# Attention in front of an FFT and MLPs: values taken from shared key chunks, and the work of each slot set out anew

## The chip, the core and the metric

The kernel runs on one core of a Trainium2 chip. The metric is device time in microseconds (us) from start to end of one execution, as a median of several. In the profile PE is TensorE (PEld its weight loads), DVE VectorE, ACT ScalarE, POOL GpSimd, SP SyncE; here SP issues most DMAs (SPq is its queue in the rows).

## The reference

```python
# attention: B=4 batches, H=8 heads, S=576 positions, D=64
scores = (q @ k.T) / sqrt(D)
mask = (rel >= 0) & (rel < 64)            # rel = own position - key position
attn = softmax(where(mask, scores, -1e9))
x = attn @ v                              # then (B, S, 512)
# first block
X = fft(fft(x, axis=1), axis=2)
u = x + real(X)
un = (u - mean) / sqrt(var + 1e-6)
x = u + relu(un @ w_ch1) @ w_ch2          # 512 -> 2048 -> 512
# second block
h = relu(x.T @ w_tok1) @ w_tok2           # tokens 576 -> 256 -> 576
u = x + h.T
out = u + relu(u @ w_ch1) @ w_ch2         # 512 -> 1536 -> 512
```

Each position looks at itself and the 63 positions before it, so 64 positions of one head need 127 keys.

## The kernel before

Every engine has its own program, written out by hand in a fixed order, and semaphores join them. All matrix work on attention is plain fp32; the FFT and the MLPs split each fp32 operand into a high and a low part and take three products, on lines 591, 592 and 593.

**Attention** goes over 20 tiles n: 4 batches b with NT = 5 tiles t each. Tiles t = 0, 1 hold 128 positions in order, t = 3, 4 hold 128 positions of the back half in reversed order (the FFT folds the two halves onto each other), and t = 2 holds the 65 in the middle. A tile's steps are: `transpose_qk` (L611, PE: q and k of one tile, each to a PSUM bank of its own, 2 and 3), `copy_qk` (ACT, L876 to L885), `scores` (L633, into banks 0 and 1), `softmax` (DVE: mask L1051, maximum L1054), `probs` (ACT: exponentials L891, with the row sums accumulated), `transpose_probs` (L646, into banks 2 and 3 again), `copy_probs` (ACT, L900), `values` (L659, into bank 4) and `normalise` (DVE, L1061 to L1067), which writes x into the tile xs.

`values` computes 64 positions at a time: for each head two matmuls, each with all 128 rows of its own window of keys as contraction, one into the upper 64 PSUM rows and one into the lower 64. Since the windows start at odd places (-64, 0, 64, 128, 257, 321, ...), v is loaded nine times per batch into nine tiles `v_in`, one for each window in `A_KEYS`; two of these windows stick out of the sequence and are 64 and 127 rows long (`load_v`, L331).

**The transforms** (the FFT as matrix products) of batch b run between the attention steps of batch b+1. xs is folded on DVE (`odd`, L1077 and L1079; `fold_end`, L1089) and on POOL (`even`, L501 and L503); `eo_high` (ACT, L914) and `eo_low` (DVE, L1099) split it. Then `seq` does five units (`seq_part`, 9 matmuls each) and `channels` three (15 matmuls each); `add_dft` on DVE makes tq from each (L1116, L1117) and adds it to x (L1119, L1120), and `add_mirror` and `scatter` on POOL take the mirrored half. The three PSUM banks 5 to 7 turn over among these units, and `released` makes PE wait until a bank's last reader is done.

**The loop over slots**: in slot n PE runs scores(n+1), part of the transforms of an earlier batch, transpose_probs(n), values(n-1), another part of the transforms, and transpose_qk(n+3). After the twentieth tile come the last transforms, and then the first MLP (its first product is an L591 with operands `unh,w1h`), the token MLP and the last MLP; the change leaves these as they are. POOL also splits the FFT's tables and the MLP weights into high and low parts (L482, L484).

## Time and profile before

| | |
|---|---|
| three timed runs | 1003.53, 1010.23, 1010.29 us |
| median | 1010.23 us |
| the profiled execution | 1000.11 us, its span 998.3 us |
| mean granted clock of TensorE | 0.972 |
| busy in the span: PE, DVE, ACT, POOL | 928.0, 335.3, 241.4, 171.4 us |

Busy time is the sum of an engine's instruction times; the span reaches from the first to the last instruction. A timeline row gives the start, the duration, engine and line, the output and inputs, for PE the tile of the array that the matmul uses (contraction rows * output columns), the shape and the number of records folded into the row; a fp32 matmul leaves two records. In square brackets stands the idle time of that engine just before the row, and what ended it. The times of matmuls overlap: the distance between the starts of two rows, the pitch, says what one costs.

### The profile page before, as it was taken

To read this page: it belongs to the slowest core of one execution; us is meant where nothing else is said; L and a number is where in the kernel's file an instruction comes from. 1 tells how busy PE (TensorE), PEld (TensorE's weight loads), DVE (VectorE), ACT (ScalarE), POOL (GpSimd) and SP (SyncE) were. 2 spreads that over 40 slices of the span, in tenths; PEclk is the share of its full clock that TensorE was granted. 3 is DMA by queue.
4 is the path that set the end of the run, shared out by engine and by line. 5 is a ranking of instruction groups with operands and counts; after the bars stand their busy time and mean duration, and the time that the engine had idled before them with its cause. 6 is when DMAs were issued, how large, how long until landed. Compare 5 with 4: busy or idle time off the path is not lost.

```text
span 998.3 us, 14854 instructions
## 1 busy us (share of the span) xinstructions
PE 928.0 (93%) x5744; PEld 828.5 (83%) x5744; DVE 335.3 (34%) x592; ACT 241.4 (24%) x688; POOL 171.4 (17%) x184
## 2 busy tenths in 40 slices
PE   5639798599999999999999999999999999999997
PEld 4528686589999899999999999888999999999996
DVE  2536768772422222222223222453121212121211
ACT  5717675421111111111111111221111111111110
POOL 0081513369620000000000089100000000000000
PEclk9869897899999999999999999999999999999999
DMA  9595652560110010010000344574010101010000
GB/s 204 137 232 109 159 132 58 160 209 25 48 64 1 1 63 0 0 63 0 35 29 1 116 127 148 181 252 147 1 64 1 64 0 57 6 34 29 32 1 32
DMA packets 112832, 75.39 MB, mean 76 GB/s; under 512 B 75336, under 2 KB 90376, under 8 KB 112780
## 3 DMA queue, kind: packets, MB, share of 16 engines
q1 hardware_dynamic: 112140, 72.58, 26.3%
q0 software_dynamic: 640, 2.10, 0.5%
q8 instruction: 36, 0.59, 0.3%
q14 instruction: 16, 0.13, 0.0%
HBM read 55.78 MB, written 18.88 MB: 75 GB/s over the span
## 4 chain that ended last, share of the span: by engine, by line
PE 82%; DVE 5%; SPq 5%; issue 3%; DMA 3%; ACT 1%; DVEq 0%
PE ps L591 26%; PE ps L593 25%; PE ps L592 25%; SPq L331 2%; PE ps L747 2%; PE ps L633 2%; SPq L322 1%; PE ps L611 1%; PE ps L659 1%; DMA yd<-x_out 1%; DMA k_in<-in_k 1%; DMA u_out<-yd 1%; PE ps L646 1%; DVE sc L1051 1%; DMA ubE<-u_out 1%
## 5 line engine op out<-in xcount | busy, mean ns | idle before, releaser
L1240 DVE SCALAR_TENSOR_TENSOR hl<-ps,hh 128x384 fp32r<-128x384 f32 x168 | 93.6, 557 | 451.8 <-ACT hh L981 451.8
L591 PE MATMUL ps<-unh,w1h 128*128 128x384 f32 x672 | 228.8, 341 | 0.1
L593 PE MATMUL ps<-unh,w1l 128*128 128x384 f32 x672 | 226.4, 337 | 0.0
L592 PE MATMUL ps<-unl,w1h 128*128 128x384 f32 x672 | 225.5, 336 | 0.0
L981 ACT ACTIVATE hh<-ps 128x384 fp32r<-128x384 f32 x168 | 82.7, 492 | 539.3 <-PE ps L593 539.3
L593 PE MATMUL ps<-w2h,hl 128*128 128x512 f32 x504 | 199.2, 395 | 0.0
L592 PE MATMUL ps<-w2l,hh 128*128 128x512 f32 x504 | 198.9, 395 | 0.0
L591 PE MATMUL ps<-w2h,hh 128*128 128x512 f32 x504 | 195.9, 389 | 0.0
L591 PEld LDWEIGHTS ps<-unh,w1h 128*128 128x128 f32 x672 | 126.3, 188 | 6.3 <-DVE unl L1175 0.6
L592 PEld LDWEIGHTS ps<-unl,w1h 128*128 128x128 f32 x672 | 126.3, 188 | 5.4
L593 PEld LDWEIGHTS ps<-unh,w1l 128*128 128x128 f32 x672 | 126.0, 188 | 0.0
L593 PEld LDWEIGHTS ps<-w2h,hl 128*128 128x128 f32 x504 | 94.5, 187 | 20.1
L592 PEld LDWEIGHTS ps<-w2l,hh 128*128 128x128 f32 x504 | 94.5, 187 | 16.3
L591 PEld LDWEIGHTS ps<-w2h,hh 128*128 128x128 f32 x504 | 94.7, 188 | 15.4
L482 POOL CAST w1h<-w_raw 128x512 fp32r<-128x512 f32 x28 | 17.3, 619 | 297.9 <-DMA w_raw<-in_moe_w_ch 297.8
L891 ACT ACTIVATE sc<-sc,smax 128x128 f32<-128x128 f32 (+1 forms) x160 | 62.0, 393 | 2.3 <-DVE smax L1054 2.2
L1175 DVE TENSOR_TENSOR unl<-ps,unh 128x512 fp32r<-128x512 f32 x36 | 24.9, 691 | 63.6 <-ACT unh L847 63.6
L611 PE MATMUL ps<-ident,q_in 128*128 128x128 f32 (+1 forms) x80 | 15.3, 325 | 27.7 <-issue 16.2
L847 ACT CAST unh<-ps 128x512 fp32r<-128x512 f32 x36 | 21.1, 586 | 73.9 <-PE ps L747 73.9
L591 PE MATMUL ps<-chh,yh 128*128 128x258 f32 (+5 forms) x60 | 20.2, 337 | 18.1 <-DVE tq L1117 18.1
L1051 DVE TENSOR_TENSOR sc<-ps,mask 128x1024 f32<-128x1024 f32 (+1 forms) x20 | 24.4, 1220 | 36.2 <-PE ps L633 36.1
L484 POOL TENSOR_TENSOR w1l<-w_raw,w1h 128x512 fp32r<-128x512 f32 x28 | 36.1, 1289 | 2.2
(117 smaller groups left out, 952.5 us busy)
## 6 DMA issues: line engine op xcount, KB each, us to landing
v_in<-in_v SPq DMA_DIRECT2D x28, 256.0 KB, 5.0
w_raw<-in_moe_w_ch SPq DMA_DIRECT2D x28, 256.0 KB, 4.2
xt<-x_out SPq DMA_DIRECT2D x20, 256.0 KB, 3.3
ub<-u_mid SPq DMA_DIRECT2D x6, 768.0 KB, 4.5
x_out<-ub SPq DMA_DIRECT2D x6, 768.0 KB, 3.5
q_in<-in_q SPq DMA_DIRECT2D x16, 256.0 KB, 5.0
k_in<-in_k SPq DMA_DIRECT2D x16, 256.0 KB, 5.3
w_raw<-in_moe_w_ch SPq DMA_DIRECT2D x4, 1024.0 KB, 7.1
```

The lines of the kernel that those rows point to most:

```text
L331: sp.dma_start(v_in[key][lo - key:hi - key, :].rearrange("p (h d) -> p h d", d=D), v[b, :, lo:hi, :].rearrange("h s d -> s h d")).then_inc ...
L484: pool.tensor_tensor(lo, raw, hi.bitcast(F32), ALU.subtract).then_inc(done, 1)
L591: mm(out_, lhs[0], rhs[0], start=first, stop=False)
L592: mm(out_, lhs[0], rhs[1], start=False, stop=False)
L593: return mm(out_, lhs[1], rhs[0], start=False, stop=last)
L611: last = nc.tensor.transpose(ps[:, 2 + half, P * pair:P * pair + rows], src[0:rows, t, 2 * pair:2 * pair + 2, :].rearrange("s h d -> s (h ...
L847: act.copy(unh[slot][:, :, P * s_:P * s_ + P], ps[:, bank, :].rearrange("p (a b) -> p a b", b=P))\
L891: last = act.activation(sc[0:rows, n % 2, g, :], sc[0:rows, n % 2, g, :], ACT.Exp, bias=smax[0:rows, n % 4, g:g + 1], accum_out=rsum[0:row ...
L981: act.activation(hh_[:, j % 2, :], ps[:, j % 4, 0:BLK], ACT.Relu).then_inc(m["h_hi"], 1)
L1051: tt(sc[0:rows, i, :, :], ps[0:rows, 0:2, :].rearrange("p a (g b) -> p (a g) b", b=P), m_, ALU.add)\
L1175: tt(unl[slot][:, :, P * s_:P * s_ + P], ps[:, bank, :].rearrange("p (a b) -> p a b", b=P), unh[slot][:, :, P * s_:P * s_ + P].bitcast(F32 ...
L1240: nc.vector.scalar_tensor_tensor(hl_[:, j % 2, :], ps[:, j % 4, 0:BLK], 0.0, hh_[:, j % 2, :].bitcast(F32), ALU.max, ALU.subtract)\
```

## The change

`values` gets its keys from five chunks of 128 rows per batch, shared by all tiles, in one tile `v_in` with a 65th column of ones for each head, so that the row sums come out of the same matmul and ACT no longer accumulates them. The chunk borders lie at positions 1, 129, 257, 385 and 513, with position 0 in the last row of the last chunk; the windows of `A_CHUNK` then cover either one whole chunk (for the second 64 rows of a tile) or the halves of two neighbouring chunks (for its first 64 rows, and for the middle tile). For a window in two halves `values` takes two matmuls with 64 contraction rows each: the half from array rows 0 to 63 stands in the first loop, next to the whole window of the same head, and the other half in a second loop behind a wait on a new semaphore, newer_half. For windows in swapped order `scores` reads kT with its halves swapped. q and k transposes share bank 2, probabilities are transposed into the score banks 0 and 1, and the values use banks 3 and 4. v is loaded with seven DMAs a batch instead of nine, of 128, 48, 15 and 1 rows.

The slot on PE becomes scores(n+1), values(n-1), transpose_probs(n), transpose_qk(n+4) in two parts with transform work between. `fold_end` and the adding of tq to x go from DVE to POOL; what is left on DVE is `combine`. POOL folds before it splits weights, and SP's order is set out anew.

```diff
-A_KEYS = ((-WIN, 0), (WIN, 2 * WIN), (193,), (321, 257), (449, 385))
+A_CHUNK = ((-1, 0), (1, 2), (3,), (5, 4), (7, 6))
...
-        at_kb = {-WIN: 120, 0: 122, WIN: 124, 2 * WIN: 126, 193: 128, 257: 130, 321: 132, 385: 152.5, 449: 29.5}
-        v_in = {key: sb(f"v_in{n}", [P, C], F32, at) for n, (key, at) in enumerate(at_kb.items())}
+        v_in = sb("v_in", [P, NT, H, D + 1], F32, 120)
...
-        U_BANKS = [5 + u % 3 for u in range((NU + 2 * KT) * LAST)] + [2, 3, 0, 1, 5, 6, 7, 5, 2, 6, 7]
+        U_DMAS = (16, 16, 32, 16, 16)
+        U_BANKS = [5 + u % 3 for u in range((NU + 2 * KT) * LAST)] + [2, 0, 1, 5, 6, 2, 3, 7, 5, 6, 4]
...
-                need(sp, att_ready, n - NT + 1)
-                for key in A_KEYS[t]:
-                    lo, hi = max(key, 0), min(key + P, S)
-                    sp.dma_start(v_in[key][lo - key:hi - key, :].rearrange("p (h d) -> p h d", d=D),
-                                 v[b, :, lo:hi, :].rearrange("h s d -> s h d")).then_inc(v_set[t], 16)
+                need(sp, att_ready, min(n - NT + 2, (b - 1) * NT + NT))
+                lo = P * t + 1
+                for at, rows in ((0, P),) if t < NT - 1 else ((0, 48), (48, 15)):
+                    sp.dma_start(v_in[at:at + rows, t, :, 0:D],
+                                 v[b, :, lo + at:lo + at + rows, :].rearrange("h s d -> s h d")).then_inc(v_set[t], 16)
+            def load_v_first(b):
+                need(sp, att_ready, (b - 1) * NT + 1)
+                sp.dma_start(v_in[P - 1:P, NT - 1, :, 0:D], v[b, :, 0:1, :].rearrange("h s d -> s h d")).then_inc(v_first, 16)
...
+            def fold_end(b):
+                rows, half = K_ROWS[2], C // 2 + 1
+                x = xs[b % 2][0:rows, 2, :]
+                pool.wait_ge(xs_ready, b * NT + 3)
+                need(pool, y_ready, NU * b)
+                for a, op in ((0, ALU.add), (1, ALU.subtract)):
+                    pool.tensor_tensor(eo_end[0:rows, a, 1:half - 1], x[:, 1:half - 1], x[:, C - 1:half - 1:-1], op)
+                pool.tensor_copy(eo_end[0:rows, :, 0:half:half - 1],
+                                 x[:, 0:half:half - 1].unsqueeze(1).broadcast_to([rows, 2, 2])).then_inc(end_folded, 1)
+            def add_dft(b, j):
+                rows, half = K_ROWS[j], C // 2 + 1
+                x, d = xs[b % 2][0:rows, j, :], tq[0:rows, (b * KT + j) % 2, :, :]
+                pool.wait_ge(z_read, b * KT + j + 1)
+                pool.tensor_tensor(x[:, 0:half], x[:, 0:half], d[:, 0, 0:half], ALU.add)
+                pool.tensor_tensor(x[:, half:C], x[:, half:C], d[:, 1, C // 2 - 1:0:-1], ALU.add).then_inc(u_ready, 1)
...
-            split_w1(0, NF1 // 4, NF1 // 4)
-            split_w1(1, NF1 // 4, NF1 // 4)
             pool.wait_ge(mirror_set, 16)
-            for b in range(B):
-                if b >= 1:
+            for n in range(TILES):
+                b, t = divmod(n, NT)
+                if t == 0 and b >= 1:
+                    if b >= 2:
...
+                if t == 4:
+                    fold_end(b)
+                    even(b, 1)
...
-            def transpose_qk(n):
...
+                src, done = ((q_in, q_flipped), (k_in, k_flipped))[half]
+                if half == 0:
+                    pe.wait_ge(qk_in[t], 32 * (b + 1))
+                    need(pe, k_copied, n)
+                else:
+                    need(pe, q_copied, n + 1)
...
-                pe.wait_ge(k_copied, n + 1)
+                pe.wait_ge(k_copied, n + 2 if t < 2 else n + 1)
+                need(pe, pT_copied, 2 * (n - 1))
                 need(pe, scores_masked, n)
...
             def transpose_probs(n):
                 rows = A_ROWS[n % NT]
                 pe.wait_ge(probs_ready, n + 1)
-                for half, copied in enumerate((q_copied, k_copied)):
-                    pe.wait_ge(copied, min(n + 3, TILES))
-                    if n + 3 > TILES:
-                        pe.wait_ge(pT_copied, 2 * n - 1 + half)
-                    stand_alone(pe)
+                pe.wait_ge(scores_masked, min(n + 2, TILES))
+                need(pe, pT_copied, 2 * n if n == TILES - 1 else 0)
+                stand_alone(pe)
+                for half in range(2):
                     for g in range(4):
-                        last = nc.tensor.transpose(ps[:, 2 + half, P * g:P * g + rows],
+                        last = nc.tensor.transpose(ps[:, half, P * g:P * g + rows],
                                                    sc[0:rows, n % 2, 4 * half + g, :], ident[0:rows, 0:rows])
                     last.then_inc(pT_ready, 1)
             def values(n):
                 b, t = divmod(n, NT)
                 pe.wait_ge(pT_copied, 2 * n + 2)
-                pe.wait_ge(v_set[t], 16 * len(A_KEYS[t]) * (b + 1))
+                pe.wait_ge(v_set[t], (32 if t == NT - 1 else 16) * (b + 1))
+                if t == 0:
+                    pe.wait_ge(v_first, 16 * (b + 1))
                 need(pe, xs_ready, n)
+                def part(g, blk, rows, v_tile, start, stop):
+                    head = 2 * (g % 4) + g // 4
+                    to = slice(0, 65) if t == 2 else slice(WIN * blk, WIN * blk + WIN)
+                    return mm(ps[to, 3 + g // 4, (D + 1) * (g % 4):(D + 1) * (g % 4 + 1)],
+                              pT[rows, n % 2, g, to], v_in[rows, v_tile, head, :], start=start, stop=stop,
+                              skip_group_check=blk == 0)
                 for g in range(H):
-                    head = 2 * (g % 4) + g // 4
-                    for blk, key in enumerate(A_KEYS[t]):
-                        to = slice(0, 65) if t == 2 else slice(WIN * blk, WIN * blk + WIN)
-                        last = mm(ps[to, 4, D * head:D * head + D], pT[:, n % 2, g, to], v_in[key][:, D * head:D * head + D],
-                                  start=True, stop=True)
+                    if t != 2:
+                        part(g, 1, slice(0, P), A_CHUNK[t][1] // 2, True, True)
+                    last = part(g, 0, slice(0, WIN), (A_CHUNK[t][0] + 1) // 2, g % 4 == 0, False)
+                last.then_inc(newer_half, 1)
+                pe.wait_ge(newer_half, n + 1)
+                for g in range(H):
+                    last = part(g, 0, slice(WIN, P), (A_CHUNK[t][0] // 2) % NT, False, True)
                 last.then_inc(att_ready, 1)
...
-            transpose_qk(0)
+            for n in range(2):
+                for half in range(2):
+                    transpose_qk(n, half)
             scores(0)
-            transpose_qk(1)
-            transpose_qk(2)
-            for n in range(TILES - 1):
+            for n in range(2, 4):
+                for half in range(2):
+                    transpose_qk(n, half)
+            for n in range(TILES):
                 b, t = divmod(n, NT)
-                scores(n + 1)
+                if n + 1 < TILES:
+                    scores(n + 1)
+                if n >= 1:
+                    values(n - 1)
                 if t == 2 and b >= 1:
                     seq(b - 1, 1)
                 if t == 3 and b >= 1:
                     seq(b - 1, 3)
-                if t == 4 and b >= 1:
-                    channels(b - 1, 0)
                 transpose_probs(n)
-                if n >= 1:
-                    values(n - 1)
+                if n + 4 < TILES:
+                    transpose_qk(n + 4, 0)
                 if t == 0 and b >= 2:
+                    channels(b - 2, 1)
+                if t == 1 and b >= 2:
                     channels(b - 2, 2)
                 if t == 1 and b >= 1:
                     seq(b - 1, 0)
@@ -724,12 +789,10 @@
                     seq(b - 1, 2)
                 if t == 3 and b >= 1:
                     seq(b - 1, 4)
-                if t == 4 and b >= 1:
-                    channels(b - 1, 1)
-                if n + 3 < TILES:
-                    transpose_qk(n + 3)
-            transpose_probs(TILES - 1)
-            values(TILES - 2)
+                if t == 4 and b >= 1 and b < LAST:
+                    channels(b - 1, 0)
+                if n + 4 < TILES:
+                    transpose_qk(n + 4, 1)
...
                     last = act.activation(sc[0:rows, n % 2, g, :], sc[0:rows, n % 2, g, :], ACT.Exp,
-                                          bias=smax[0:rows, n % 4, g:g + 1], accum_out=rsum[0:rows, n % 4, g:g + 1])
+                                          bias=smax[0:rows, n % 4, g:g + 1])
...
-            copy_qk(0)
-            copy_qk(1)
-            copy_qk(2)
+            for n in range(4):
+                copy_q(n)
+                copy_k(n)
             probs(0)
...
             def normalise(n):
...
+                dve.wait_ge(att_ready, n + 1)
+                o = ps[0:rows, 3:5, 0:4 * (D + 1)].rearrange("p a (g d) -> p a g d", d=D + 1)
+                r = rsum[0:rows, n % 4, :].rearrange("p (a g) -> p a g", a=2)
+                nc.vector.tensor_scalar(r, o[:, :, :, D], SUM_EPS, None, ALU.add).then_inc(row_sum, 1)
```

PE in batch 0, from the scores of the middle tile (ps<-kT,qT 65x128) to the first values, before:

```order
L633 MATMUL ps<-kT,qT 65x128 [waits scores_masked,q_copied,k_copied]
L633 MATMUL ps<-kT,qT 65x128 x7
L646 MATMUL ps<-ident,sc 128x128 [waits probs_ready,q_copied]
L646 MATMUL ps<-ident,sc 128x128 x3
L646 MATMUL ps<-ident,sc 128x128 [waits k_copied]
L646 MATMUL ps<-ident,sc 128x128 x3
L659 MATMUL ps<-v_in_63,pT 64x64 [waits v_set0,pT_copied]
L659 MATMUL ps<-v_in_64,pT 64x64
```

The same engine and place after (L694 transposes probabilities, L658 q and k, L682 scores, L708 values):

```order
L694 MATMUL ps<-ident,sc 128x128 [waits probs_ready,scores_masked]
L694 MATMUL ps<-ident,sc 128x128 x7
L658 MATMUL ps<-ident,q_in 128x64 [waits qk_in4,k_copied]
L658 MATMUL ps<-ident,q_in 128x64 x3
L658 MATMUL ps<-ident,k_in 128x64 [waits q_copied]
L658 MATMUL ps<-ident,k_in 128x64 x3
L682 MATMUL ps<-kT,qT 65x128 [waits scores_masked,pT_copied,q_copied,k_copied]
L682 MATMUL ps<-kT,qT 65x128 x7
L708 MATMUL ps<-v_in,pT 64x65 [waits v_first,v_set0,pT_copied]
L708 MATMUL ps<-v_in,pT 64x65 x15
L708 MATMUL ps<-v_in,pT 64x65 [waits newer_half]
L708 MATMUL ps<-v_in,pT 64x65 x7
```

The transposes of q and k now stand between transpose_probs and the scores, with a wait of their own for each half, and the values are 16 matmuls, a wait, and 8 more.

POOL behind the last table split (chl), where the first batch's fold begins, before:

```order
L482 CAST chh<-ch_raw 128x514
L484 TENSOR_TENSOR chl<-ch_raw,chh 128x514 [waits pool_step]
L482 CAST w1h<-w_raw 128x512 [waits w1_in0]
L484 TENSOR_TENSOR w1l<-w_raw,w1h 128x512 [waits pool_step]
L482 CAST w1h<-w_raw 128x512
L484 TENSOR_TENSOR w1l<-w_raw,w1h 128x512 [waits pool_step]
L501 TENSOR_TENSOR eo<-xs_76 128x512 [waits xs_ready,mirror_set]
L503 TENSOR_TENSOR eo<-eo 128x255 [waits even_sum]
```

The same place on POOL after (L529 and L530 are fold_end, L517 and L519 the even fold):

```order
L498 CAST chh<-ch_raw 128x514
L500 TENSOR_TENSOR chl<-ch_raw,chh 128x514 [waits pool_step]
L529 TENSOR_TENSOR eo_end<-xs_68 65x255 [waits xs_ready,mirror_set]
L529 TENSOR_TENSOR eo_end<-xs_68 65x255
L530 COPY eo_end<-xs_68 65x2x2
L517 TENSOR_TENSOR eo<-xs_68 128x512 [waits xs_ready]
L519 TENSOR_TENSOR eo<-eo 128x255 [waits even_sum]
L517 TENSOR_TENSOR eo<-xs_68 128x512 [waits xs_ready]
L519 TENSOR_TENSOR eo<-eo 128x255 [waits even_sum]
L498 CAST w1h<-w_raw 128x512 [waits w1_in0]
```

The weight splits, which wait for their DMA, now stand behind the folds.

DVE behind the twentieth tile's scores, where the transforms of the third batch are finished, before:

```order
L1099 TENSOR_TENSOR eol<-eo,eoh 128x2x257 [waits eo_hi]
L1061 TENSOR_SCALAR rsum<-rsum 128x8 [waits probs_ready]
L1063 RECIPROCAL rsum<-rsum 128x8 [waits row_sum]
L1067 TENSOR_TENSOR xs_77<-ps,rsum 128x2x4x64 [waits u_out1_4,att_ready,row_sum]
L1077 TENSOR_TENSOR eo<-xs_77 128x512 [waits y_ready,xs_ready]
L1079 TENSOR_TENSOR eo<-eo 128x255 [waits odd_sum]
L1116 TENSOR_TENSOR tq<-ps,qs 128x258 [waits u_ready,mirror_ready,z_sin]
L1117 TENSOR_TENSOR tq<-ps,qs 128x258
```

The same place on DVE after (L1181 and L1182 are combine, L1140 to L1145 normalise):

```order
L1164 TENSOR_TENSOR eol<-eo,eoh 128x2x257 [waits eo_hi]
L1181 TENSOR_TENSOR tq<-ps,qs 128x258 [waits u_ready,mirror_ready,z_sin]
L1182 TENSOR_TENSOR tq<-ps,qs 128x258
L1140 TENSOR_SCALAR rsum<-ps 128x8 [waits att_ready]
L1142 RECIPROCAL rsum<-rsum 128x8 [waits row_sum]
L1145 TENSOR_TENSOR xs_69<-ps,rsum 128x2x4x64 [waits u_out1_4,row_sum]
L1153 TENSOR_TENSOR eo<-xs_69 128x512 [waits y_ready,xs_ready]
L1155 TENSOR_TENSOR eo<-eo 128x255 [waits odd_sum]
```

The two tq instructions went ahead of the normalising and folding of the last tile.

## Rows read from the trace of the kernel before

**Rows 1.** Busy time in stretches: stretch, sum, engines, clock, DMA share, GB/s

```profile
20.00:40.00 20.00, 17.20 (x253) 14.47 (x251) 10.45 (x16) 17.24 (x71) 0.00 (x0) 0.83 0.51 89
...
60.00:80.00 20.00, 5.94 (x66) 5.11 (x67) 7.28 (x10) 7.90 (x29) 15.22 (x17) 0.66 0.90 225
...
220.00:240.00 20.00, 20.00 (x105) 18.39 (x104) 4.89 (x9) 2.55 (x6) 18.91 (x22) 1.00 0.29 92
```

**Rows 2.** Waits from 0 to 280 us: waiting, waited for, us, times, longest

```profile
PE ps L591 <- DVE tq L1117: 18.1, 6, 7.7
ACT eoh L914 <- POOL eo L503: 21.4, 4, 18.6
```

**Rows 3.** SP's queue, timeline: loads of 128 rows (x2) and the 127-row load

```profile
50.99 1.39 SPq L331 DMA_DIRECT2D v_in<-in_v  x2
...
76.48 14.35 SPq L331 DMA_DIRECT2D v_in<-in_v  x1
```

**Rows 4.** PE, timeline, slots 7 to 9

```profile
85.72 1.15 PE L659 MATMUL ps<-v_in,pT 128*64 128x64 f32 x32
86.80 0.42 PE L591 MATMUL ps<-seqh,eoh_end 65*128 65x322 f32 x1
87.06 0.31 PE L592 MATMUL ps<-seql,eoh_end 65*128 65x322 f32 x1
87.21 0.32 PE L593 MATMUL ps<-seqh,eol_end 65*128 65x322 f32 x1
...
88.26 0.60 PE L611 MATMUL ps<-ident,q_in 128*128 128x128 f32 x4
88.70 0.60 PE L611 MATMUL ps<-ident,k_in 128*128 128x128 f32 x4
89.23 1.10 PE L633 MATMUL ps<-kT,qR 64*64 64x128 f32 x32
90.26 0.41 PE L591 MATMUL ps<-seqh,eoh_end 65*128 65x322 f32 x1
...
91.69 1.03 PE L646 MATMUL ps<-ident,sc 128*128 128x128 f32 x8
92.56 1.11 PE L659 MATMUL ps<-v_in,pT 128*65 128x64 f32 x16
93.48 0.34 PE L591 MATMUL ps<-seqh,eoh_end 65*1 65x322 f32 x1
```

**Rows 5.** PE's weight loads, timeline, at a change of the tile's shape

```profile
98.03 0.19 PEld L592 LDWEIGHTS ps<-chl,yh 128*128 128x128 f32 x1
98.15 0.19 PEld L593 LDWEIGHTS ps<-chh,yl 128*128 128x128 f32 x1
98.47 0.18 PEld L591 LDWEIGHTS ps<-chh,yh 1*128 1x128 f32 x1
```

**Rows 6.** Groups of instructions, 0 to 219 us: busy, mean ns, idle before

```profile
L1051 DVE TENSOR_TENSOR sc<-ps,mask 128x1024 f32<-128x1024 f32 (+1 forms) x20 | 24.4, 1220 | 36.2 <-PE ps L633 36.1
L900 ACT COPY pT<-ps 128x512 f32<-128x512 f32 (+1 forms) x40 | 20.0, 548 | 8.5 <-PE ps L646 8.3
```

**Rows 7.** PE, timeline: first rows of transpose_probs(0), (5), (6), (19), first MLP product

```profile
19.44 1.06 PE L646 MATMUL ps<-ident,sc 128*128 128x128 f32 x8 [2.82 <-ACT sc L891]
...
54.32 1.60 PE L646 MATMUL ps<-ident,sc 128*128 128x128 f32 x8
...
77.52 1.13 PE L646 MATMUL ps<-ident,sc 128*128 128x128 f32 x8 [1.11 <-ACT qR L882]
...
182.41 1.06 PE L646 MATMUL ps<-ident,sc 128*128 128x128 f32 x8 [1.86 <-ACT sc L891]
...
218.67 0.45 PE L591 MATMUL ps<-unh,w1h 128*128 128x384 f32 x1
```

**Rows 8.** DVE, timeline, behind the last tile

```profile
191.47 0.16 DVE L1061 TENSOR_SCALAR rsum<-rsum 128x8 f32<-128x8 f32 x1
...
194.65 0.41 DVE L1116 TENSOR_TENSOR tq<-ps,qs 128x258 f32<-128x258 f32 x1
```

More of the change, by code:

```diff
@@ L59, in constants, with band, halves @@
     j = np.arange(2 * WIN)[None, :]
[L60 to L68 removed]
+    full = np.arange(P)[:, None]
+    def band(ahead):
+        return (ahead >= 0) & (ahead < WIN)
+    def halves(ok, swap):
+        return np.concatenate([ok[:, WIN:], ok[:, :WIN]], 1) if swap else ok
+    natural, turned = band(p + WIN - 1 - j), band(2 * WIN - 1 - p - j)
+    first = natural & ((j >= WIN - 1) | (full >= WIN))
+    end = np.where(full == 0, j == 2 * WIN - 1, turned)
+    mask = []
+    for ok, chunks in zip((first, natural, band(full + WIN - 1 - j), turned, end), A_CHUNK):
+        blocks = [halves(ok, i % 2) for i in chunks]
+        mask.append(np.where(full < WIN, blocks[0], blocks[-1]) if len(blocks) == 2 else blocks[0])
+    mask = np.where(np.stack(mask, 1), 0.0, MASKED).astype(np.float32)
     s = np.arange(KT * P)[:, None]
@@ L867, in _, with copy_q @@
             act.wait_ge(cleared, 1)
-            def copy_qk(n):
+            def copy_q(n):
                 t, rows = n % NT, ROWS[n % NT]
-                q_, k_ = [ps[:, 2 + half, :].rearrange("p (a b) -> p a b", b=P) for half in range(2)]
+                q_ = ps[:, 2, :].rearrange("p (a b) -> p a b", b=P)
                 near = 65 if t == 2 else 0
@@ L932, in _ @@
                 b, t = divmod(n, NT)
+                copy_probs(n)
+                if n + 4 < TILES:
+                    copy_q(n + 4)
                 if t == 2 and b >= 1:
```

256 lines of the change are left out of this document (122 added, 134 removed).

## The prediction

> **What bounds the kernel now.** I read the stretches first [rows 1]. From 220 us on PE is busy 20.00 of 20 us at a granted clock of 1.00, and the change leaves that part alone, so all it can move is the front: from the start to the first MLP product at 218.67 [rows 7]. There PE has holes: 17.20 of 20 us at a clock of 0.83, and 5.94 at 0.66 between 60 and 80. I use the starts of transpose_probs, tp(n) for short, as milestones [rows 7]: tp(0) at 19.44, tp(5) at 54.32, tp(6) at 77.52, tp(19) at 182.41. One slot of 23.2 us stands out, from tp(5) to tp(6). The list of waits [rows 2] says why: ACT waits 18.6 us in one piece for POOL's fold, which stands behind weight splits that wait for a DMA, and that DMA came late because SP's queue is held by 127-row loads: 14.35 us for one, against 1.39 for two loads of 128 rows [rows 3]. The rest of PE's loss is waits for tq, 18.1 us in six. Away from these holes the slots are PE's own: in slots 7 to 9 the rows follow each other without a gap [rows 4].
>
> **The change part by part.**
>
> *The values, the term that decides.* Before, a tile's 16 matmuls alternate between two column halves of the array and overlap: 85.72 to 86.80, 1.08 us. The middle tile has 8 with nothing to pair: 92.56 to 93.48, 0.92, or 0.115 each [rows 4]. After, the first group is again 16, but in turns one with 128 contraction rows on 64 columns and one with 64 rows on 64 columns; the shape of the tile changes at every one. What a change of shape costs is seen in the rows. Weight loads normally run ahead, pitch 0.12; at the change to 1*128 the next one starts 0.32 after the last instead, 0.20 late [rows 5]. From values (128*64) to the transforms, the first matmul takes 0.26 (86.80 to 87.06) where the next takes 0.15, 0.11 more; from scores (64*64), 1.03 us in all, to the transforms it is the same place in the order [rows 4]. One change goes free: into the 65*1 matmuls, which follow at 93.48 [rows 4]. So a matmul in the first group costs its 0.107 (the 0.115 without its share of one change at the end) and between 0.11 and 0.20 for the change. I take 0.15, between the two: 16 x 0.257 = 4.1 us; the ends are 3.5 and 4.9. The wait on newer_half empties the pipe once: 0.2 to 0.3, sized by the 0.20. The second group is 8 matmuls in one column half, 8 x 0.115 = 0.92. V = 4.1 + 0.25 + 0.92 = 5.25 us (4.6 to 6.1) against 1.08 for the 16 tiles with t not 2, and 0.92 + 0.25 + 0.92 = 2.1 against 0.92 for the four middle ones. Is it on the path? In after's order the values stand between scores(n+1) and tp(n), and all of PE's later work is queued behind them. What they can cover is the 1.22 us mask on DVE [rows 6] that tp(n) now waits for.
>
> The Trainium skill, page "TensorEngine Tiling (Array Packing)", section Key Properties, says that a change of the tiling mode, not just of the tile, drains TensorE. That speaks against this order of matmuls. By it V would be near the value taken; if only the tile and not the mode counted, V would be the pairs' price in the rival below. The weight load that comes 0.20 late agrees with it; the free step to 65*1 does not.
>
> *The plain slot (batch 0).* After tp(n), 0.87, come q's transposes, 0.44 [rows 4], then two waits: scores(n+2) need the score banks back from copy_probs (two halves of 0.55 [rows 6], the second ending about 0.7 behind the transposes), and k's transposes need bank 2 back from copy_q, which ACT does after copy_probs. So k starts some 2.3 us behind tp(n). Then k 0.5, scores 1.05, V 5.25: 9.1 a slot. tp(0) to tp(5) is 4 x 9.1 + 5.3 for the slot with the middle tile's values and shorter steps = 41.7, against 34.9: **+6.8**. PE held a clock of 0.83 in this stretch before; if it falls again in the waits, some 4 more. I take 2.
>
> *The start.* One bank for q and k of four tiles, where there were two, makes a ladder: eight steps of transpose (about 0.9) and copy (0.55) with hand-overs, some 1.7 each; probs(0) stands on ACT behind the eighth. With the first at 6.7 as before, the 1.3 of ACT's table load, 13.6 for the steps, and about 5.5 for the rest of scores(0), the exponentials and hand-overs beside or behind it, tp(0) comes at about 27 against 19.44: **+7.5** (+4 to +9).
>
> *The hole.* tp(5) to tp(6) was 23.2. POOL's fold now stands ahead of the weight splits, and no load has 127 rows; the tables, queued ahead of tile 6's q and k, can be split by 45 us, before the fold is due. Then it is a slot of 9.1: **-14.1**. If loads of 48, 15 or 1 rows were as slow a row as the one of 127, 15 rows would be 1.7 us, hidden four tiles ahead.
>
> *Slots 6 to 18, tp(6) to tp(19).* PE is the bound in each, so I add its steps: tp 0.87, q 0.44, k 0.5, scores 1.05, V 5.25 are 8.1, and a seq unit is about 1.5 (0.15 a product, nine, and a change), a channels step about 2.2. By t of slot n:
> - t=1: 8.1 + two seq units, with 1.3 of wait for eo_low(0) in the first batch = 12.4; with channels in place of the wait, 13.3; in the last batch, without q and k, 12.3.
> - t=2: two seq units, the middle tile's values, 65-row transposes: 7.65, 7.65, and 6.7 without q and k.
> - t=3: one seq unit: 9.5, 9.5; the last, without q, k and scores, 7.5.
> - t=4 and t=0: one channels step each: 10.3, four times.
> The sum is 12.4 + 13.3 + 12.3 + 22.0 + 26.5 + 41.2 = 127.7 against 104.9: **+22.8**. It already contains the gain from tq's waits ahead of the tail, about 9 of the 18.1 us [rows 2], since the channels are spread over three slots; the values cost 11 x 4.2 and 3 x 1.2 in this stretch, 50 us.
>
> *The tail.* combine stands ahead of the last tile's normalise and fold on DVE; that is 191.47 to 194.65, 3.2 us [rows 8], on the path to the 7.7 us wait [rows 2], and fold_end ahead of it goes to POOL, some 0.7: **-3.9**. values(19) with 5.25 lies in that same wait.
>
> *Costed at nothing.* ACT loses the accumulating, but isn't last in any slot here. POOL gains about 20 us of adding, in slots of 9 to 13 us in which it has a fold or two splits; without that cover u would be stored later, and the next batch but one would wait. SP's new order loads four tiles ahead.
>
> Sum: 7.5 + 6.8 + 2 - 14.1 + 22.8 - 3.9 = +21 on the profiled 1000.1 us: 1021. The median of the runs is 10 above the profiled time, so in its terms **1031**. The ends of V alone make it -10 and +13; with the start and the clock, 1015 to 1046.
>
> **The rivals.**
>
> *The pairs still overlap* (faster). If a matmul on columns 64 to 127 may run beside one on columns 0 to 63 although their rows differ, the first group costs 1.08 as now and V is about 2.3. That is 2.95 x 16 = 47 us less; some 10 come back, as DVE's mask, fold and eo_low in the slots at a batch's border are then late by 1 to 2 us, and the plain slot is held at 6.4 by mask and copies. 1000.1 + 21 - 47 + 10 = 984, in the median's terms 994. It decides once V is under about 3.2. For: the pairs overlap now, with two tiles of one shape. Against: the late weight loads [rows 5].
>
> *Half of it* (no change): the change costs only the overlap, not the emptying: 16 x 0.115 and 0.25 and 0.92, V = 3.0 to 3.2. 21 - 32 + 5 = -6, so 994, in the median's terms 1004.
>
> *The clock falls in the values* (much slower). Where PE idled, the granted clock went to 0.66 [rows 1]. If a group with a gap behind every matmul counts as such a stretch, V is near 7 us and the rest of the slot slower too: 16 x 1.8 and 16 x 1.3, 50 more, 1081; 1060 to 1110. For: 0.83 at 17.2 busy of 20. Against: between 85 and 94 us the pitches are those of full clock right through the changes of shape [rows 4].
>
> *The change doesn't do what it says*: POOL's fold is still late in slot 5. At most 10 of the 14.1 are lost, 1041, inside the forecast's range.
>
> **How the numbers follow.** Forecast 0.55 (with the last rival), pairs overlap 0.15, half 0.14, clock 0.16. The forecast is the likeliest, 1031, its own range 1015 to 1046. For 8 in 10 the range takes in the half case and the clock's nearer part, 998 to 1075; what it leaves out is the overlap's 0.15 and a third of the clock's. A measurement of this kernel can tell about 1% from no change, 1000 to 1020. Faster by more: the overlap, 0.15. Within: the half case and the forecast's lower edge, 0.18. Slower: the rest, 0.67.
>
> **What would show it.** The first group of values, between its first row and the second group's, is 3.5 to 4.9 us (forecast), 1.1 (overlap) or 1.9 (half). Plain slots are 9 us. The slot from tp(5) to tp(6) is under 10, with no wait of ACT for POOL. tp(0) is near 27. SP's queue shows no step of 14 us. The wait before channels in the tail falls to about 4. From the first MLP product on nothing differs. I am wrong if the values take under 3 us, or if the hole in slot 5 stays.

## The result, and the profile after

| | before | after | forecast |
|---|---|---|---|
| median of 4 runs | 1006.88 us | 1067.92 us (1065.93 to 1070.27) | 1031 |
| ratio, 95% interval | | 1.0616 (1.0546 to 1.0685) | 1.021 |
| span of the profiled execution | 998.3 us | 1063.8 us | |
| mean granted clock of TensorE | 0.972 | 0.942 | |

The change costs 61 us where 21 were forecast. Busy time of the changed kernel in stretches of 20 us (stretch, sum, then PE, PEld, DVE, ACT, POOL, the granted clock, DMA share, GB/s); [rows 1] has two of these stretches of before:

```profile
20.00:40.00 20.00, 16.33 (x124) 12.68 (x124) 5.38 (x7) 8.04 (x23) 9.12 (x10) 0.64 0.92 206
60.00:80.00 20.00, 18.16 (x165) 14.21 (x164) 8.01 (x9) 8.80 (x25) 4.09 (x5) 0.74 0.38 81
80.00:100.00 20.00, 19.32 (x115) 16.13 (x115) 7.31 (x9) 6.81 (x17) 6.66 (x7) 0.50 0.32 79
160.00:180.00 20.00, 19.89 (x215) 17.37 (x214) 9.92 (x19) 9.31 (x27) 8.65 (x10) 0.95 0.10 22
200.00:220.00 20.00, 19.89 (x115) 16.11 (x116) 7.89 (x11) 5.05 (x14) 8.90 (x10) 0.50 0.23 72
```

From 80 to 260 us PE hardly waits any more: it is busy for 19.3 to 19.9 of every 20 us. But its clock is 0.50, that is 1.2 of 2.4 GHz, through whole stretches, and the counts behind PE (115 records against 215) say that about half as much gets done. A busy share near 1 is no sign of a good stage here.

The milestones of [rows 7] and the values, PE's timeline after (L694 transpose_probs, L708 values):

```profile
26.57 1.06 PE L694 MATMUL ps<-ident,sc 128*128 128x128 f32 x8 [1.39 <-DVE sc L1125]
...
82.17 1.97 PE L694 MATMUL ps<-ident,sc 128*128 128x128 f32 x8
87.62 8.62 PE L708 MATMUL ps<-v_in,pT 128*64 128x65 f32 x48
96.17 1.97 PE L694 MATMUL ps<-ident,sc 128*128 128x128 f32 x8
...
165.85 5.39 PE L708 MATMUL ps<-v_in,pT 128*64 128x65 f32 x48
172.61 0.66 PE L694 MATMUL ps<-ident,sc 65*128 65x65 f32 x8
...
249.30 1.97 PE L694 MATMUL ps<-ident,sc 128*128 128x128 f32 x8
254.49 6.83 PE L708 MATMUL ps<-v_in,pT 128*64 128x65 f32 x48
261.25 0.58 PE L638 MATMUL ps<-chh,yh 128*128 128x258 f32 x1
...
284.36 0.45 PE L638 MATMUL ps<-unh,w1h 128*128 128x384 f32 x1
```

| stretch | before | forecast | after | off by |
|---|---|---|---|---|
| start to tp(0) | 19.4 | 27 | 26.6 | -0.4 |
| tp(0) to tp(5) | 34.9 | 41.7 (+2 for the clock) | 55.6 | +13.9 |
| tp(5) to tp(6) | 23.2 | 9.1 | 14.0 | +4.9 |
| tp(6) to tp(19) | 104.9 | 127.7 | 153.1 | +25.4 |
| tp(19) to first MLP product | 36.3 | 32.4 | 35.1 | +2.7 |

From there to PE's end it is 773.6 us against 773.7. The same row of 48 records lasts 5.39 us at one place and 8.62 at another, with the clock. And it is in the values that the clock falls. One tile's values, and the busy time of the stretches in which they lie:

```profile
62.68 6.44 PE L708 MATMUL ps<-v_in,pT 128*64 128x65 f32 x48
```

```profile
64.00:66.00 2.00, 2.00 (x17) 1.48 (x16) 1.27 (x2) 0.00 (x0) 0.00 (x0) 1.00 1.21 239
66.00:68.00 2.00, 1.94 (x16) 1.54 (x15) 0.00 (x0) 0.00 (x0) 0.00 (x0) 0.61 0.26 42
68.00:70.00 2.00, 2.00 (x16) 1.88 (x15) 0.78 (x3) 0.00 (x0) 0.00 (x0) 0.50 0.00 0
```

From 20 us to the first MLP product the clock falls to 0.50 thirteen times. Eleven of these falls come inside the values of a tile, as here; the first two, at 22 and 29 us, come ahead of the first values. PE's weight loads of the faster one, where the clock was 1.00:

```profile
165.85 4.05 PEld L708 LDWEIGHTS ps<-v_in,pT 128*64 128x64 f32 x32 [0.17 <-issue]
170.10 1.00 PEld L708 LDWEIGHTS ps<-v_in,pT 64*64 64x64 f32 x16 [0.20 <-PE ps L708]
171.17 0.19 PEld L638 LDWEIGHTS ps<-seqh,eoh_end 65*128 65x128 f32 x1
```

The first group (x32, two records a matmul) takes 4.05 us, the wait on newer_half 0.20, the second group 1.07 to the next work: 5.32 from the first value matmul to the next work, where the forecast had 4.1 + 0.25 + 0.92. At full clock the values cost what the prediction said.

### The profile page after: what moved, and what is told of

It is laid out like the page before. It is cut to its first block, busy times and chain, and to the rows that moved or that the text cites. A ratio compares the mean times of both kernels' runs of the same rounds, so it can differ in the third digit from the quotient of the medians.

```text
span 1063.8 us, 15302 instructions
## 1 busy us (share of the span) xinstructions
PE 1032.5 (97%) x6064; PEld 910.7 (86%) x6064; DVE 317.0 (30%) x556; ACT 227.6 (21%) x528; POOL 190.4 (18%) x220
## 4 chain that ended last, share of the span: by engine, by line
PE 93%; DMA 2%; DVE 1%; issue 1%; ACT 1%; SPq 1%; DVEq 0%; ACTq 0%
PE ps L638 25%; PE ps L640 24%; PE ps L639 24%; PE ps L708 11%; PE ps L694 3%; PE ps L658 3%; PE ps L682 2%; PE ps L810 1%; DMA yd<-x_out 1%; DMA u_out<-yd 1%; DMA ubE<-u_out 1%; DVE yd L1336 0%; DMA mask<-in_mask 0%; DVE xdl L922 0%; SPq L442 0%
## 5 line engine op out<-in xcount | busy, mean ns | idle before, releaser
L708 PE MATMUL ps<-v_in,pT 64*64 64x65 f32 (+2 forms) x896 | 115.4, 271 | 1.2
L708 PEld LDWEIGHTS ps<-v_in,pT 64*64 64x64 f32 (+2 forms) x896 | 89.3, 164 | 28.1 <-PE ps L708 4.3
L639 PEld LDWEIGHTS ps<-w2l,hh 128*128 128x128 f32 x504 | 94.6, 188 | 16.1
L960 ACT ACTIVATE sc<-sc,smax 128x128 f32<-128x128 f32 (+1 forms) x160 | 48.9, 396 | 0.0
L969 ACT COPY pT<-ps 128x512 f32<-128x512 f32 (+1 forms) x40 | 21.1, 546 | 127.3 <-PE ps L694 127.3
L500 POOL TENSOR_TENSOR w1l<-w_raw,w1h 128x512 fp32r<-128x512 f32 x28 | 36.6, 1306 | 2.2
```

The costliest lines, as they stand in the source:

```text
L500: pool.tensor_tensor(lo, raw, hi.bitcast(F32), ALU.subtract).then_inc(done, 1)
L639: mm(out_, lhs[0], rhs[1], start=False, stop=False)
L708: return mm(ps[to, 3 + g // 4, (D + 1) * (g % 4):(D + 1) * (g % 4 + 1)], pT[rows, n % 2, g, to], v_in[rows, v_tile, head, :], start=start, ...
L960: last = act.activation(sc[0:rows, n % 2, g, :], sc[0:rows, n % 2, g, :], ACT.Exp, bias=smax[0:rows, n % 4, g:g + 1])
```

## The experiments

Ratios are to the kernel before, run on the same chip beside each; V is the time from a tile's first value matmul to PE's next work.

**Grouped.** After, with the first group in another order.

```diff
+                if t != 2:
+                    for g in range(H):
+                        part(g, 1, slice(0, P), A_CHUNK[t][1] // 2, True, True)
                 for g in range(H):
-                    if t != 2:
-                        part(g, 1, slice(0, P), A_CHUNK[t][1] // 2, True, True)
                     last = part(g, 0, slice(0, WIN), (A_CHUNK[t][0] + 1) // 2, g % 4 == 0, False)
```

> The changed kernel, with the first group of values in another order: all 8 matmuls with 128 contraction rows first, then the 8 with 64 rows; nothing left out. Two changes of shape a tile instead of sixteen. Theory (the change of shape costs 0.15 us each, and the gaps it leaves behind every matmul also bring the clock down): values of a tile take 8 x 0.115 + 8 x 0.115 + 0.3 + 0.92 + 0.3 = 3.1 to 3.3 us instead of 5.4 to 8.6, the granted clock is above 0.9 in every 20 us from 100 to 260, and the time is about 985 to 1000. Rival 1 (the clock falls because only half of the array is used, whatever the order): the values take 3.2 us at full clock and up to 6 at half, the clock stays between 0.5 and 0.9 in places, and the time is 1015 to 1040. Rival 2 (the slots are held by the new waits on bank 2 and the score banks, not by the values): the time stays within 15 us of 1068.

1000.27 us, ratio 0.9885 (0.9821 to 0.9949). PE's timeline of one tile's values:

```profile
137.59 3.42 PE L708 MATMUL ps<-v_in,pT 128*64 128x65 f32 x48
140.94 1.09 PE L694 MATMUL ps<-ident,sc 128*128 128x128 f32 x8
```

One stretch of the same kernel, as above:

```profile
100.00:120.00 20.00, 19.88 (x234) 17.50 (x233) 13.99 (x20) 12.99 (x38) 12.39 (x14) 1.00 0.61 161
```

V is 3.35 in 13 of the 16 tiles with t not 2, and the granted clock reads 1.00 in every stretch from 0 to 180. One place doesn't fit that reading: transpose_probs(0) takes 1.94 us, and the scores behind it also run at about half the rate.

```profile
27.55 1.94 PE L694 MATMUL ps<-ident,sc 128*128 128x128 f32 x8 [1.39 <-DVE sc L1126]
```

The same matmuls in another order save 68 us by the medians (74 by the ratios, each taken on one chip). Of these, 16 x (5.32 - 3.35) = 32 are the changes of shape themselves at full clock. The other 36 or more are put down to the clock as what is left; that it makes PE's rows longer is seen directly (transpose_probs takes 1.97 instead of 1.06 to 1.09). Rival 1 (half of the array used) and rival 2 (the new waits) fall.

**By twos.** Half as many changes of shape as after.

```diff
-                for g in range(H):
+                for at in range(0, H, 2):
                     if t != 2:
-                        part(g, 1, slice(0, P), A_CHUNK[t][1] // 2, True, True)
-                    last = part(g, 0, slice(0, WIN), (A_CHUNK[t][0] + 1) // 2, g % 4 == 0, False)
+                        for g in range(at, at + 2):
+                            part(g, 1, slice(0, P), A_CHUNK[t][1] // 2, True, True)
+                    for g in range(at, at + 2):
+                        last = part(g, 0, slice(0, WIN), (A_CHUNK[t][0] + 1) // 2, g % 4 == 0, False)
```

> The changed kernel, with the first group of values in twos: two matmuls with 128 rows, two with 64 rows, and so on; nothing left out. 8 changes of shape a tile instead of 16 (the changed kernel) or 2 (grouped). At full clock the first group is then 8 x 0.257 + 8 x 0.115 = 3.0 us and a tile's values 4.2, between 3.35 and 5.39. Theory (the clock falls where the gaps left by the changes are dense): the clock falls less often than in the changed kernel, stays near 1.00 in most stretches of 20 us, and the time is 1000 + 16 x 0.85 = 1014, up to 1025. Rival (any repeated change of shape lets the clock fall): stretches at 0.5 to 0.8 as in the changed kernel, 1035 to 1050.

1009.03 us, ratio 1.0037 (1.0005 to 1.0070), 5 us under the sum. PE's timeline of one tile's values, and then two stretches:

```profile
113.11 4.26 PE L708 MATMUL ps<-v_in,pT 128*64 128x65 f32 x48
117.31 1.09 PE L694 MATMUL ps<-ident,sc 128*128 128x128 f32 x8
```

```profile
80.00:100.00 20.00, 18.70 (x229) 16.76 (x228) 11.07 (x18) 9.88 (x28) 7.36 (x8) 1.00 0.59 129
100.00:120.00 20.00, 19.89 (x236) 16.78 (x235) 11.93 (x18) 12.12 (x35) 6.81 (x8) 1.00 0.58 145
```

V is 4.20, as worked out from 0.257 and 0.115 a matmul. From 60 us on the clock of the profiled execution is 1.00; it fell in the first slots alone (0.75 and 0.83 between 20 and 60). So not every change brings the clock down: at 8 a tile it held, at 16 it didn't.

**The shapes alone, in the kernel before.**

```diff
+                        part = slice(0, WIN if t != 2 and blk == 0 else P)
-                        last = mm(ps[to, 4, D * head:D * head + D], pT[:, n % 2, g, to], v_in[key][:, D * head:D * head + D],
-                                  start=True, stop=True)
+                        last = mm(ps[to, 4, D * head:D * head + D], pT[part, n % 2, g, to],
+                                  v_in[key][part, D * head:D * head + D], start=True, stop=True)
```

> The kernel before, with one thing changed: in values of the tiles other than the middle one, the matmul of a tile's first 64 rows contracts over the first 64 keys of its window alone (the other 64 keys are left out), so that the shape of the tile changes at each of the 16 matmuls, as in the changed kernel's first group. The number of matmuls and all else stay. Theory (a change of shape costs 0.15 us and the overlap): values go from 1.08 to 16 x 0.257 = 4.1 us at full clock, and the clock falls in them; 16 x 3 = 48 us less what the hole at 55 to 77 us takes up, plus 10 to 40 for the clock: 1045 to 1090. Rival (the changed kernel is slow by its new order and its waits): values stay under 2 us, and the time within 10 us of the kernel before.

1044.46 us, ratio 1.0362 (1.0309 to 1.0415), half a microsecond under the theory's range. A tile's values (L660) in PE's timeline, and then one stretch:

```profile
195.99 4.18 PE L660 MATMUL ps<-v_in,pT 64*64 64x64 f32 x32
```

```profile
80.00:100.00 20.00, 20.00 (x121) 15.98 (x120) 5.37 (x10) 8.85 (x39) 0.14 (x1) 0.50 0.28 59
```

V is 4.11 at full clock and up to 6.46 at the lower one, where it was 1.08 [rows 4] (behind tile 4 and the last one a wait adds to it); the stretch is full from end to end at a clock of 0.50. No order, wait or bank of the changed kernel is in this one.

**The control: one small shape.** As above, with `part = slice(0, WIN if t != 2 else P)`.

> As the run before it, but both matmuls of a pair contract over the first 64 keys alone (the other 64 keys of both windows are left out): as many matmuls on fewer rows, of one shape throughout. Theory: values stay at 1.08 us, the clock as in the kernel before, the time within 8 us of it. Rival (matmuls on half of the rows bring the clock down or don't overlap): values 1.9 us or more, 15 us or more above.

1013.06 us, ratio 1.0040 (1.0001 to 1.0078). The same row of PE's timeline:

```profile
87.72 1.15 PE L660 MATMUL ps<-v_in,pT 64*64 64x64 f32 x32
```

V stays at 1.08 at full clock, and from 80 to 100 us, where PE is busy for 19.4 of 20 us, the clock is 1.00. It is the alternation, not the smaller matmul.

**Quarters.** After, with one shape for all values of a tile; the two row halves work on different banks in each turn.

```diff
-                              skip_group_check=blk == 0)
-
-                for g in range(H):
-                    if t != 2:
-                        part(g, 1, slice(0, P), A_CHUNK[t][1] // 2, True, True)
-                    last = part(g, 0, slice(0, WIN), (A_CHUNK[t][0] + 1) // 2, g % 4 == 0, False)
-                last.then_inc(newer_half, 1)
-                pe.wait_ge(newer_half, n + 1)
-                for g in range(H):
-                    last = part(g, 0, slice(WIN, P), (A_CHUNK[t][0] // 2) % NT, False, True)
+                              skip_group_check=True)
+
+                for turn in range(2):
+                    for i in range(4):
+                        for half in range(2):
+                            g, rows = 4 * ((turn + half) % 2) + i, slice(WIN * half, WIN * half + WIN)
+                            for blk in range(1 if t == 2 else 2):
+                                chunk = A_CHUNK[t][blk] + (A_CHUNK[t][blk] % 2) * (1 - half)
+                                last = part(g, blk, rows, chunk // 2 % NT, turn == 0 and i == 0, turn == 1)
+                    if turn == 0:
+                        last.then_inc(newer_half, 1)
+                        pe.wait_ge(newer_half, n + 1)
```

> The changed kernel, with every value matmul cut to 64 contraction rows on 64 columns, so that the shape never changes inside a tile: two turns of 16 matmuls with the wait between them, in the first the lower array rows on the first four heads and the upper rows on the other four, in the second the other way round; nothing left out. Theory: the four quarters overlap as in scores (16 matmuls of twice the columns in 1.03 us), a turn takes 0.55 to 0.7, values of a tile 1.4 to 1.7 us, the clock is near 1.00 from 60 us on, and the time is 965 to 985, faster than both kernels. Rival 1 (clock falls for another reason than the changes of shape): values 1.5 to 3, clock below 0.9 in places, 990 to 1010. Rival 2 (matmuls in quarters that write the same bank don't overlap): a turn takes 1.0 to 1.9, values 2.5 to 4, the time 995 to 1030.

975.56 us, ratio 0.9655 (0.9603 to 0.9707): faster than both. PE's timeline of one tile's values, and then two stretches:

```profile
89.40 1.44 PE L708 MATMUL ps<-v_in,pT 64*64 64x65 f32 x64
90.99 1.06 PE L694 MATMUL ps<-ident,sc 128*128 128x128 f32 x8
```

```profile
100.00:120.00 20.00, 19.08 (x324) 16.96 (x321) 11.97 (x22) 13.76 (x42) 14.48 (x19) 1.00 0.40 121
160.00:180.00 20.00, 15.30 (x59) 13.39 (x60) 8.48 (x18) 1.92 (x5) 14.82 (x18) 0.52 0.46 144
```

32 matmuls and a wait take 1.4 to 1.6 us (V is longer where PE then waits for something else), 0.3 of what 24 took or less. With the values mended, the whole change is worth 33 us: tp(0) to tp(5) is 29.2 (34.9 before), tp(5) to tp(6) 7.3 (23.2), tp(6) to tp(19) 91.1 (104.9), against a start of 27.2 (19.4). In the tail (tp(19) to the first MLP product, 37.5 us, 36.3 before) PE now waits 4.05 us for tq, and the clock falls behind that.

**The hole in slot 5, its two causes apart and together**, all in the kernel before. The 127-row load of [rows 3] starts at 76.48, too late to make this hole; the one that can have made it is in the first batch, ahead of the tables, as one of two loads in this row of SP's queue. Behind it, the start of POOL's fold:

```profile
24.72 15.26 SPq L331 DMA_DIRECT2D v_in<-in_v  x2
...
69.59 1.26 POOL L501 TENSOR_TENSOR eo<-xs 128x512 f32<-128x512 f32 x1
```

The edit of the load:

```diff
-                    sp.dma_start(v_in[key][lo - key:hi - key, :].rearrange("p (h d) -> p h d", d=D),
-                                 v[b, :, lo:hi, :].rearrange("h s d -> s h d")).then_inc(v_set[t], 16)
+                    for at, to in ((lo, hi),) if (hi - lo) % 16 == 0 else ((lo, lo + 112), (lo + 112, hi)):
+                        sp.dma_start(v_in[key][at - key:to - key, :].rearrange("p (h d) -> p h d", d=D),
+                                     v[b, :, at:to, :].rearrange("h s d -> s h d")).then_inc(v_set[t], 16)
...
-                pe.wait_ge(v_set[t], 16 * len(A_KEYS[t]) * (b + 1))
+                pe.wait_ge(v_set[t], 16 * (len(A_KEYS[t]) + (t == NT - 1)) * (b + 1))
```

> The kernel before, with the one load of 127 rows cut in two, 112 and 15 rows; nothing else changes. Theory of the hole (the 127-row load holds SP's queue, so the tables, q and k and the weights come late): no step of over 3 us in SP's queue, tables 12 us earlier, the 4.8 us wait for k gone, the slot from tp(5) to tp(6) down from 23 to 10 to 14 us, and the time 10 to 16 us below the kernel before. Rival (POOL's order makes the hole, and its own work lasts as long wherever the tables come): tp(5) to tp(6) stays over 18 us, the time within 6 us.

POOL's order:

```diff
-            split_w1(0, NF1 // 4, NF1 // 4)
-            split_w1(1, NF1 // 4, NF1 // 4)
             pool.wait_ge(mirror_set, 16)
...
                 if b >= 1:
+                    if b == 1:
+                        split_w1(0, NF1 // 4, NF1 // 4)
+                        split_w1(1, NF1 // 4, NF1 // 4)
                     split_w2(b - 1, NF1 // 4, 1)
```

> The kernel before, with POOL's two first weight splits moved behind the first batch's two folds; SP's queue and all else stay. If POOL's order alone makes the hole: the fold starts at about 62 us instead of 69.6, right behind the tables, tp(5) to tp(6) is 13 to 16 us instead of 23, and the time 6 to 9 us below the kernel before. If the late tables make it: tp(5) to tp(6) stays over 19 us and the time within 5 us.

> The kernel before with both remedies for the hole in slot 5: the 127-row load cut in 112 and 15, and POOL's folds ahead of the weight splits. Alone they took 10 and 6 us off the time. Theory (two causes in a row, a late table and then a late fold): the fold starts at 49 to 52 us, tp(5) to tp(6) is 8 to 10 us as in the kernel with quarters (7.3), the time 14 to 18 us below the kernel before. Rival (either remedy uncovers the same next wait): tp(5) to tp(6) stays over 13 us, the time within 3 us of the kernel with the cut load alone (996).

| | time, ratio | fold starts | tp(5) to tp(6) |
|---|---|---|---|
| before | | 69.6 us | 23.2 us |
| load cut | 996.15, 0.9901 (0.9867 to 0.9935) | 58.3 us | 15.2 us |
| folds first | 1000.99, 0.9958 (0.9914 to 1.0001) | 63.3 us | 16.1 us |
| both | 993.57, 0.9864 (0.9822 to 0.9906) | 49.8 us | 9.1 us |

With the load cut, SP's queue has no long step, the tables reach POOL at 36.6, and the folds (L502) then wait behind the weights (L483, w_raw). Its timeline, SP's row first, then POOL's:

```profile
24.51 3.77 SPq L332 DMA_DIRECT2D v_in<-in_v  x3
...
36.56 0.72 POOL L483 CAST seqh<-seq_raw 128x644 fp32r<-128x644 f32 x1 [36.11 <-DMA ch_raw<-in_dft_ch]
...
53.93 0.61 POOL L483 CAST w1h<-w_raw 128x512 fp32r<-128x512 f32 x1 [4.63 <-DMA w_raw<-in_moe_w_ch]
...
58.26 1.25 POOL L502 TENSOR_TENSOR eo<-xs 128x512 f32<-128x512 f32 x1
```

In the slot each remedy alone leaves nearly half of the hole; both together close it. In the time the folds alone are not clear of no change (the interval reaches 1.0001), and both together are not clear of the cut load alone (the intervals overlap). The profiled execution of the cut load lost 7 us again in the tail (43.7 us against 36.3, with a clock of 0.57 from 180 to 200), so its time understates what it does in the slot.

**Two banks at the start.** Quarters, with k of the first four tiles in bank 4.

```diff
+                bank = 4 if half == 1 and n < 4 else 2
                 if half == 0:
                     pe.wait_ge(qk_in[t], 32 * (b + 1))
-                    need(pe, k_copied, n)
+                    need(pe, q_copied if n < 4 else k_copied, n)
                 else:
-                    need(pe, q_copied, n + 1)
+                    need(pe, k_copied if n < 4 else q_copied, n if n < 4 else n + 1)
...
-                         ps[:, 2, :].rearrange("p (a b) -> p a b", b=P)[:, :, 0:rows]).then_inc(k_copied, 1)
+                         ps[:, 4 if n < 4 else 2, :].rearrange("p (a b) -> p a b", b=P)[:, :, 0:rows]).then_inc(k_copied, 1)
```

> The kernel with quarters (the fastest so far, 975), with k of the first four tiles transposed into bank 4, which is free until the first values, so that q and k have a bank each at the start as in the kernel before; nothing left out. The start was costed at +7.5 us by the ladder of one bank: theory, tp(0) falls from 27.2 to 21 to 23 us and the time by 4 to 6. Rival (the start is held by ACT's copies and by probs(0), which stands behind all eight of them, not by the bank): tp(0) stays at 25 or more and the time within 2 us.

966.97 us, ratio 0.9615 (0.9566 to 0.9664). That is 8.6 below quarters by the medians and 4 by the ratios, whose intervals overlap. In the profiled execution tp(0) is at 21.4, 5.8 earlier, and the first MLP product 6.0 earlier: the one bank was the ladder.

**The tail, two steps**, on that kernel. First combine(LAST - 1, 0) on DVE moves up behind odd(LAST, 1), and its z_sine on ACT ahead of two casts:

> The kernel with quarters and two banks at the start (967), with the third batch's first combine and the sine copy that it waits for moved up in the tail: the copy ahead of ACT's two casts, combine ahead of DVE's preparation for the MLP; nothing left out. In the tail PE waits 4.0 us for tq, and the clock is at its lower level for some 20 us behind that wait. Theory (the wait brings the clock down, so taking it away gives back more than itself): the stretch from tp(19) to the first MLP product falls from 36.4 to 27 to 30 us, with a clock above 0.9, and the time by 6 to 9. Rival 1 (the wait alone): 33 us, 3 to 4 less. Rival 2 (another wait takes its place, eo_low or the bank): 35 or more.

969.97 us, ratio 0.9605 (0.9559 to 0.9650): no gain that can be told from noise, and 38.4 us from tp(19) to the first MLP product, where it was 36.4: rival 2. PE's waits in the tail (timeline), and then the stretch behind them:

```profile
154.52 0.36 PE L638 MATMUL ps<-chh,yh 128*128 128x258 f32 x1 [0.60 <-DVE tq L1185]
162.44 0.45 PE L638 MATMUL ps<-chh,yh 128*65 128x258 f32 x1 [5.69 <-DVE tq L1185]
```

```profile
160.00:180.00 20.00, 16.07 (x62) 14.16 (x63) 6.42 (x12) 3.02 (x6) 13.15 (x16) 0.50 0.20 70
```

Then the next combine and its z_sine as well:

```diff
             z_sine(LAST - 1, 0)
             eo_high(LAST, 2)
+            z_sine(LAST - 1, 1)
             eo_high(LAST, 1)
-            z_sine(LAST - 1, 1)
...
             eo_low(LAST, 2)
+            combine(LAST - 1, 1)
             eo_low(LAST, 1)
             normalise(TILES - 1)
             odd(LAST, 0)
-            combine(LAST - 1, 1)
```

> The run before it took the first wait for tq away in the tail (0.6 us left of 4.0), and a second one, for the next combine, grew from 1.35 to 5.7 us, since that combine stands behind the last tile's normalise and fold on DVE; the clock fell behind it. Here that combine and its sine copy move up as well, ahead of those; nothing left out. Theory (the last wait ahead of the transforms brings the clock down): no wait of PE over 2 us between tp(19) and the first MLP product, that stretch 28 to 31 us instead of 38.4, clock above 0.9, the time 6 to 9 us below the kernel before it (967 to 970). Rival (the last tile's fold, the end of DVE's chain, comes 0.8 us later and PE waits there instead): 35 us or more, the time within 2 us.

963.89 us, ratio 0.9577 (0.9530 to 0.9624), the lowest median of all, though its interval overlaps with those of the two kernels before it. From tp(19) to the first MLP product it is 34.2 us, between the two theories: no wait for tq is over 1.9 us, but the clock still falls. Two stretches of it:

```profile
150.00:160.00 10.00, 7.41 (x105) 6.57 (x104) 9.58 (x23) 4.03 (x8) 4.02 (x5) 0.93 1.02 303
160.00:170.00 10.00, 10.00 (x39) 8.42 (x38) 3.64 (x5) 0.89 (x2) 9.30 (x12) 0.50 0.24 91
```

PE idles 2.6 of 10 us, and the next 10, without a gap, run at 0.50.

## Why the prediction was right in its sign and wrong in its size

*The values at full clock: right.* A matmul in turns was forecast at 0.257 and took 0.253 (4.05 by 16), the wait 0.25 and 0.20, V 5.25 and 5.32; the middle tile 2.1 and 2.30. Some luck was in it: the 0.15 for a change was taken midway between two rows, with 0.11 and 0.20 as its ends. The Trainium skill, page "TensorEngine Tiling (Array Packing)", section Key Properties, says that a change of the tiling mode, not just of the tile, drains TensorE. The traces agree: 5.32 us with the mode changing, 1.4 to 1.6 with the tile changing at every matmul in one mode. The changes of shape are shown to be the cause from both sides, by taking them out of after (grouped, quarters) and by putting them alone into before.

*The clock: the step that failed.* The prediction wrote "if it falls again in the waits, some 4 more. I take 2" for batch 0, and nothing for later slots. Measured, the clock adds 36 us or more, as what is left between grouped and after. It falls in the values, not in waits: eleven of its thirteen falls come there, and PE is at 19.9 of 20 busy where the clock is 0.50. The prediction had this case as a rival at 0.16, with 1060 to 1110; the time, 1068, is inside it. Its argument against ("the pitches are those of full clock right through the changes of shape") took stretches with one change between long runs of like matmuls as evidence for sixteen in a row. By twos shows that with eight the clock still held from 60 us on. What the clock goes by isn't shown by these runs.

*Batch 0 and the slots 6 to 18.* Where the clock was up, the slots came out as summed: slot 12 took 7.6 (7.65 forecast), slot 13 9.9 (9.5), slot 17 6.8 (6.7). Where it was down, slot 14 took 13.1 and slot 15 17.2 (both 10.3). The terms were right, their unit was not. Grouped and by twos show it over the whole stretch: with their own V in ten tiles, the sum of 127.7 becomes 127.7 - 10 x 1.9 = 108.7 and 127.7 - 10 x 1.05 = 117.2, and they took 108.0 and 116.5 with the clock at 1.00. After, it was 153.1. (The stretch has ten such tiles, not eleven, so the prediction's 50 us for the values in it should be 46; the sum has it right.) Batch 0 was also over for another reason than the values' price: in grouped it took 37.6 us, where the forecast with its V gives 34.1, and 2.3 of the difference are in the first slot, which begins at about half the rate.

*The start: right.* +7.1 us against +7.5, and two banks take 5.8 back, in the kernel with quarters.

*The hole: right in mechanism.* The slot took 14.0 instead of 9.1 us with the clock at 0.50 throughout, its values alone 8.55 instead of 5.25; grouped, at full clock, has 7.2. Both causes named are shown, though the load in [rows 3] was not the one that made the hole. The tables came early enough: after, POOL splits the first one at 30.5 us (48.1 before) and its folds wait for xs alone, and ACT has no wait for POOL up to the first MLP product.

*The tail: wrong by its cover.* It took 35.1 us where 32.4 were forecast. tq was ready at 257.3, 8.0 us behind tp(19), so combine did move up; but values(19), "in that same wait", stretched from 5.3 to 6.8 behind channels at half clock, and ended at 261.25, last. In by twos, with V = 4.2 and the clock at 1.00, the tail is 29.8.

*The rivals.* "The pairs still overlap" didn't happen. "Half of it" didn't happen either; grouped comes near its price (3.35) by taking the changes out. "The change doesn't do what it says" fell: ACT no longer waits for POOL's fold.

## What to carry to other kernels

Count the changes of tile shape in the order in which matmuls are issued, not only the matmuls: here 14 changes a tile could be taken out by reordering a loop, and all of them by cutting the larger matmuls to the smaller shape, which made more matmuls and 0.3 of the time or less. When PE is busy throughout and a stage is still slow, read the granted clock beside the busy share before looking for waits, and price an edit that thins out PE's work at both clock levels. When a wait ahead of long PE work is removed, look for the next one in the same place: the tail went from 36.4 to 38.4 us with one wait gone and to 34.2 with two, short of the 28 to 31 expected.

## What the runs showed of the hardware that was not expected

- 16 changes of shape a tile brought the clock to 0.50 for over 20 us at a time while PE was marked busy for 19.9 of 20 us (20.00 with the shapes alone, in the kernel before); with 8 a tile it stayed at 1.00 from 60 us on.
- Matmuls of one shape, 64 rows on 64 columns, may change row half or column half from one to the next and still overlap: 32 with 65 columns and one wait took 1.4 us, where 24 in two shapes took 5.3.
- The long step of SP's queue is not a matter of few rows or an odd number: loads of 112 and 15 rows and one more together took 3.77 us; with the 127-row load in one piece the same place took 15.26, and such a load alone 14.35 [rows 3].
